# 32-by-32 block transposes on the vector engine in place of TensorE's transposes, in an mLSTM with two dense layers

## The chip, the cores and the metric

The kernel runs on one core of a Trainium2 chip. The metric is the device time of one execution in microseconds, lower being better; the time of a kernel is the median of its runs. Engines are named as in the profile: PE (TensorE), PEld (its weight loads), DVE (VectorE), ACT (ScalarE), POOL (GpSimd), SP (the queue that issues most transfers).

## The reference

A gated recurrence (mLSTM) over 768 steps for 4 batches and 8 heads of width 40 gives 3072 rows of 320 features; two dense layers follow.

```python
for t in range(S):                                   # q, k, v, o_gate: (4, 8, 768, 40)
    m_new = np.maximum(f_gate[:, :, t] + m, i_gate[:, :, t])
    f_stab = np.exp(f_gate[:, :, t] + m - m_new)
    i_stab = np.exp(i_gate[:, :, t] - m_new)
    C = f_stab[..., None, None] * C + i_stab[..., None, None] * np.einsum('bhd,bhe->bhde', vt, kt)
    n = f_stab[..., None] * n + i_stab[..., None] * kt
    y[:, :, t] = sigmoid(o) * np.einsum('bhde,bhe->bhd', C, qt) / max(|n . qt|, 1)
x = y as (3072, 320)
x = relu(x @ w_in)**2 @ w_out                        # layer 1: 320 -> 2048 -> 320
return elu(x @ w_in2) @ w_out2                       # layer 2: 320 -> 2048 -> 320
```

## The kernel before

The 3072 rows are 24 tiles of 128 rows; tile g is chunk g // 4 of batch g % 4. Three tiles make a block (T = 3), so each layer has 8 blocks, and a block goes through the 2048 hidden features in 16 slices (NF = 16). One slice of one block is a **step** t, 256 in all: steps 0 to 127 are layer 1 (blocks 0 to 7), steps 128 to 255 layer 2 (blocks 8 to 15). j is the slice within its block.

A step on PE is `first_product(t)`, 8 matmuls that give the hidden slice in a PSUM bank `hps[t % 2]`, then whatever attention work is due, then `second_product(t - 3)`, 9 matmuls that add an older slice's part of the output to `acc`. Numbers are split into a high and a low part (`xth`/`xtl`, `ghi`/`glo`, `win`, `wout`) and multiplied as fp32r. `first_product(t)` waits for `g_ready` of step t - 2, since it overwrites that step's bank.

Between the two products the slice is activated. In layer 1 ACT makes the relu (L551) and its square `ghi` (L554), DVE the exact square (L777), POOL `glo` (L428). In layer 2 DVE takes the minimum with 0 (L799), ACT its exponential (L592), DVE puts the two together (L802, this sends `g_ready`), ACT makes `ghi` (L597), POOL `glo` (L436). Each engine works through its own queue strictly in the order in which the program was written.

The dense products need a tile with features on the partitions, so every tile is transposed once for each layer, 3 transposes of 128 by 128 on PE. For layer 1 `x1_transposed(g)` turns the attention's result `x1` of tile g into the bank `A2`, at the step that `transposed_at` gives: 5 steps after the tile's scores (`tile_at(t, 5)`). For layer 2 `x2_transposed` turns tile i of `x2`, the first layer's output, into `A0`, `A1` or `A2` at the slices `X2_STEPS = (7, 9, 11)` of blocks 7 to 14, for the block after. POOL first makes a copy of the tile's last 64 features twice side by side (`copy_rest`, L378). In both cases ACT then copies the bank to `xth` (`x_hi`, L484), and DVE subtracts that from the bank to give `xtl` (`x_lo`, L685), which sends `xt_ready`; the block's first product waits for it.

Attention work of tiles 3 to 23 lies between the products of layer 1. Tile g's scores come at step `start_of(g)`, three tiles in 16 steps, and DVE has for each the products with the scores (L633), the reciprocal of the gate (L622), the low part of k (L618), the state (L644, L647), the sum with the state's share (L655), and `finish` (L664 to L680), which leaves the tile in `x1[g % 2]`. In block 7 there is no attention left; ACT, DVE and POOL instead split the second layer's weights, DVE with `split_lo` (L692, L694) in each step.

Of the kernel before, what the change touches and what calls it, by code (L numbers as in the profile page):

```python
# [21 lines left out]
T = 3  # L22
# [19 lines left out]
SPARE = 6  # L42
X2_STEPS = (7, 9, 11)

# [21 lines left out]
def transposed_at(t):  # L66

    return 2 * T - 1 if t == NF - 1 else tile_at(t, 5) if t != NF else None


def mlstm_two_dense_layers(nc, gates_ends, gates_inner, qk, q_trios, kvo, w_all, m_dram, out):
    with ExitStack() as ctx:
# [6 lines left out]
        def f32(ap):  # L79
# [26 lines left out]
        x1 = [sb(f"x1_{i}", [P, 3 * P]) for i in range(2)]  # L106
        x2_rest = [sb(f"x2_rest_{i}", [P, 2, REM]) for i in range(2)]
        ident = sb("ident", [P, P])
# [3 lines left out]
        last = sb("last", [P, B, H])  # L112
        m0 = sb("m0", [P, 2])

# [26 lines left out]
            "diag_ready inter_ps inter_ready intra_ps hsum_ready den_neg den_max den_ready rden_ready gated_ready "  # L141
            "x_ready rest_ready xt_ps xth_ready xt_ready h_ps relu_ready hneg_ready e_ready g_ready ghi_ready "
            "glo_ready g_used acc_free win_hi win_lo win_lo_first wout_hi wout_lo out_done_0 out_done_1 out_done_2").split()
# [194 lines left out]
        def _(pool):  # L338
# [35 lines left out]

            def copy_rest(i):
                pool.wait_ge(s["acc_free"], i + 1)
                wait(pool, "xt_ps", TILES + i - 1)
                nc.gpsimd.tensor_copy(x2_rest[i % 2][:], x2[:, i, 2 * P:DM].unsqueeze(1).broadcast_to([P, 2, REM]))\  # L378
                    .then_inc(s["rest_ready"], 1)

            def split_out_lo(n):
# [27 lines left out]
            for block in range(2 * BLOCKS):  # L409
                for j in range(NF):  # L410
# [23 lines left out]
                    else:  # L434
# [3 lines left out]
                        if block == BLOCKS and j < LAG + 1:  # L438
                            split_out_lo(2 * NF - LAG - 1 + j)
                    if BLOCKS - 1 <= block < 2 * BLOCKS - 1 and j + 2 in X2_STEPS:  # L440
                        copy_rest(T * (block + 1 - BLOCKS) + X2_STEPS.index(j + 2))

        @program.scalar
        def _(act):
# [100 lines left out]
            for block in range(2 * BLOCKS):  # L545
                for j in range(NF):
                    t = NF * block + j
                    if block < BLOCKS:
# [12 lines left out]
                        if g is not None:  # L561
                            x_hi(g, (g // T) % 2, g % T, A2)
                        g = tile_at(t, -5)
# [18 lines left out]
                        if block == BLOCKS - 1:  # L582
                            if j >= 1:
                                split_hi(NF + j - 1)
                            if j >= LAG + 1:
                                split_out_hi(NF + j - LAG - 1)
                            if j in X2_STEPS:
                                w = X2_STEPS.index(j)
                                x_hi(TILES + w, 0, w, (A0, A1, A2)[w])
                    else:  # L590
# [11 lines left out]
                        if block < 2 * BLOCKS - 1 and j in X2_STEPS:  # L602
                            w = X2_STEPS.index(j)
                            x_hi(T * (block + 1) + w, (block + 1) % 2, w, (A0, A1, A2)[w])
            empty_acc(2 * BLOCKS - 1)

        @program.vector
        def _(dve):
# [49 lines left out]
            def finish(g):  # L658
# [15 lines left out]
                dve.wait_ge(s["gated_ready"], g + 1)  # L674
                wait(dve, "xt_ps", g - 1)
                x = x1[g % 2]
# [84 lines left out]
            for block in range(2 * BLOCKS):  # L761
                for j in range(NF):
                    t = NF * block + j
                    if block < BLOCKS:
# [20 lines left out]
                        if g is not None:  # L785
                            x_lo(g, (g // T) % 2, g % T, A2)
                        g = tile_at(t, 0)
                        if g is not None:
                            weigh(g)
                        if block == BLOCKS - 1:  # L790
                            if j >= 1:
                                split_lo(NF + j - 1)
                            if j in X2_STEPS:
                                w = X2_STEPS.index(j)
                                x_lo(TILES + w, 0, w, (A0, A1, A2)[w])
                    else:
# [7 lines left out]
                        if block == BLOCKS and j == 0:  # L804
                            split_lo(2 * NF - 1)
                        if block < 2 * BLOCKS - 1 and j in X2_STEPS:
                            w = X2_STEPS.index(j)
                            x_lo(T * (block + 1) + w, (block + 1) % 2, w, (A0, A1, A2)[w])

        @program.tensor  # L810
        def _(pe):
# [19 lines left out]
            def state_added(g):  # L831
# [3 lines left out]
                if g == 0:  # L835
                    pe.wait_ge(s["a_col_ready"], 2)
                elif g <= T:
                    pe.wait_ge(s["state_ready"], g)
                else:
                    pe.wait_ge(s["xt_ready"], g)  # L840
                for h in range(H):
# [22 lines left out]

            def transposed(src, rest, bank):
                for kk in range(2):
                    nc.tensor.transpose(bank[:, kk * P:(kk + 1) * P], src[:, kk * P:(kk + 1) * P], ident[:])  # L867
                nc.tensor.transpose(bank[:, 2 * P:3 * P], rest, ident[:]).then_inc(s["xt_ps"], 1)  # L868

            def x1_transposed(g):  # L870
                pe.wait_ge(s["x_ready"], g + 1)
                if g == 0:
                    pe.wait_ge(s["p_ready"], 1)
                elif g < T:
                    pe.wait_ge(s["xt_ready"], g)
                else:
                    pe.wait_ge(s["state_ready"], to_state(g + 1))
                transposed(x1[g % 2], x1[g % 2][:, 2 * P:3 * P], x_bank(g))

            def x2_transposed(i, w):  # L880
                pe.wait_ge(s["acc_free"], i + 1)
                pe.wait_ge(s["rest_ready"], i + 1)
                pe.wait_ge(s["xt_ready"], TILES + i - T + 1)
                if i < T:
                    pe.wait_ge(s["den_ready"], TILES)
                transposed(x2[:, i, :], x2_rest[i % 2][:].rearrange("p a n -> p (a n)"), (A0, A1, A2)[w])

# [70 lines left out]
            for block in range(2 * BLOCKS):  # L958
                for j in range(NF):
# [18 lines left out]
                    if g is not None:  # L978
                        within(g)
                    if BLOCKS - 1 <= block < 2 * BLOCKS - 1 and j in X2_STEPS:  # L980
                        w = X2_STEPS.index(j)
                        x2_transposed(T * (block + 1 - BLOCKS) + w, w)
                    if t >= LAG and j > 0:
# [48 lines left out]
```

## Time and profile before

| | |
|---|---|
| time, median of 3 runs | 850.2 us (846.85 to 851.44) |
| the profiled execution: its time | 848.54 us |
| its span, first to last instruction | 846.6 us |
| PE busy | 834.1 us, 99% of the span |
| DVE busy | 478.1 us, 56% |
| ACT busy | 441.2 us, 52% |
| POOL busy | 405.3 us, 48% |
| mean granted TensorE clock | 0.982 |

Shares are of the span; the busy time of PE is that of pipelined matmuls with modelled ends. The clock is a share of full speed, 2.4 GHz.

### The profile page before, as it was taken

To read this page: it belongs to the slowest core of one execution; us is meant where nothing else is said; L and a number is where in the kernel's file an instruction comes from. 1 tells how busy PE (TensorE), PEld (TensorE's weight loads), DVE (VectorE), ACT (ScalarE), POOL (GpSimd) and SP (SyncE) were. 2 spreads that over 40 slices of the span, in tenths; PEclk is the share of its full clock that TensorE was granted. 3 is DMA by queue.
4 is the path that set the end of the run, shared out by engine and by line. 5 is a ranking of instruction groups with operands and counts; after the bars stand their busy time and mean duration, and the time that the engine had idled before them with its cause. 6 is when DMAs were issued, how large, how long until landed. Compare 5 with 4: busy or idle time off the path is not lost.

```text
span 846.6 us, 15096 instructions
## 1 busy us (share of the span) xinstructions
PE 834.1 (99%) x5568; PEld 821.4 (97%) x5568; DVE 478.1 (56%) x823; ACT 441.2 (52%) x960; POOL 405.3 (48%) x419
## 2 busy tenths in 40 slices
PE   8999999999999999999999999999999999999998
PEld 7888999999999999999999999999999999999998
DVE  5898676665674766655637844344444344444442
ACT  4676564655655655566436554444444444444443
POOL 2697554654554645545436653333334343333332
PEclk6599999999999999999999999999999999999999
DMA  8774543453553444435132300000000000000000
GB/s 248 237 213 123 164 117 107 107 130 89 148 156 91 124 117 108 107 107 146 43 103 69 103 1 2 24 1 24 1 24 1 24 1 24 1 17 9 1 24 24
DMA packets 28257, 66.94 MB, mean 79 GB/s; under 512 B 9400, under 2 KB 15384, under 8 KB 25624
## 3 DMA queue, kind: packets, MB, share of 16 engines
q1 hardware_dynamic: 27608, 64.54, 27.0%
q10 hardware_dynamic: 576, 1.44, 0.5%
q8 instruction: 44, 0.72, 0.4%
q14 instruction: 29, 0.24, 0.1%
HBM read 60.87 MB, written 4.03 MB: 77 GB/s over the span
## 4 chain that ended last, share of the span: by engine, by line
PE 91%; DVE 4%; DMA 1%; issue 1%; POOL 1%; ACT 1%; SPq 0%; DVEq 0%; POOLq 0%
PE hps L937 41%; PE acc L951 39%; PE att L862 4%; PE att L827 2%; PE att L853 2%; PE att L842 1%; PE att L867 1%; DMA raw<-in_qk 1%; DVE gate L622 1%; DVE win L694 1%; PE att L868 1%; POOL wout L384 0%; PE acc L827 0%; DMA m_rows<-x 0%; DVE wts L633 0%
## 5 line engine op out<-in xcount | busy, mean ns | idle before, releaser
L937 PE MATMUL hps<-xth,win 128*128 128x384 f32 x1280 | 349.9, 338 | 1.4 <-DVE hact L802 1.0
L951 PE MATMUL acc<-wout,ghi 128*128 128x320 f32 x1536 | 347.4, 313 | 0.0
L937 PE MATMUL hps<-xtl,win 128*128 128x384 f32 x768 | 259.5, 338 | 0.0
L951 PEld LDWEIGHTS acc<-wout,ghi 128*128 128x128 f32 x1536 | 257.7, 188 | 0.4 <-POOL glo L436 0.3
L951 PE MATMUL acc<-wout,glo 128*128 128x320 f32 x768 | 237.3, 309 | 0.0
L436 POOL TENSOR_TENSOR glo<-hact,ghi 128x384 fp32r<-128x384 f32 x128 | 130.3, 1018 | 218.2 <-ACT ghi L597 218.2
L937 PEld LDWEIGHTS hps<-xth,win 128*128 128x128 f32 x1280 | 229.1, 188 | 2.1 <-issue 2.0
L428 POOL TENSOR_TENSOR glo<-hact,ghi 128x384 fp32r<-128x384 f32 x128 | 132.5, 1036 | 192.1 <-DVE hact L777 191.9
L551 ACT ACTIVATE hact<-hps 128x384 f32<-128x384 f32 x128 | 62.7, 490 | 165.7 <-PE hps L937 165.6
L937 PEld LDWEIGHTS hps<-xtl,win 128*128 128x128 f32 x768 | 144.6, 188 | 0.0
L951 PEld LDWEIGHTS acc<-wout,glo 128*128 128x128 f32 x768 | 144.0, 188 | 0.0
L592 ACT ACTIVATE hact<-hact 128x384 f32<-128x384 f32 x128 | 67.3, 526 | 132.3 <-DVE hact L799 132.3
L777 DVE SCALAR_TENSOR_TENSOR hact<-hps,hact 128x384 f32<-128x384 f32 x128 | 70.5, 552 | 111.1 <-ACT hact L551 108.6
L799 DVE TENSOR_SCALAR hact<-hps 128x384 f32<-128x384 f32 x128 | 71.1, 555 | 104.0 <-PE hps L937 104.0
L802 DVE SCALAR_TENSOR_TENSOR hact<-hact,hps 128x384 f32<-128x384 f32 x128 | 71.0, 554 | 76.6 <-ACT hact L592 76.6
L597 ACT ACTIVATE ghi<-hact 128x384 fp32r<-128x384 f32 x128 | 67.3, 526 | 74.5 <-DVE hact L802 74.5
L554 ACT ACTIVATE ghi<-hact 128x384 fp32r<-128x384 f32 x128 | 67.2, 525 | 4.0
L474 ACT ACTIVATE wts<-wts,a_col 128x128 f32<-128x128 f32 x192 | 60.5, 388 | 4.1 <-DMA wts<-m_rows 4.1
L622 DVE RECIPROCAL gate<-gate 128x320 f32<-128x320 f32 x24 | 51.4, 2142 | 0.1
L342 POOL TENSOR_TENSOR q<-raw,q 40x512 fp32r<-40x512 f32 x40 | 50.7, 1286 | 0.0
L685 DVE TENSOR_TENSOR xtl<-att,xth 128x384 fp32r<-128x384 f32 x48 | 26.8, 557 | 29.6 <-ACT xth L484 29.4
L862 PEld LDWEIGHTS att<-kvo,wts 128*128 128x128 f32 x336 | 42.0, 198 | 0.2 <-issue 0.2
(136 smaller groups left out, 696.2 us busy)
## 6 DMA issues: line engine op xcount, KB each, us to landing
raw<-in_qk SPq DMA_DIRECT2D x20, 960.0 KB, 7.2
wts<-m_rows SPq DMA_DIRECT2D x24, 512.0 KB, 8.6
kvo<-in_kvo SPq DMA_DIRECT2D x21, 484.0 KB, 7.9
x<-in_w_all SPq DMA_DIRECT2D x12, 352.0 KB, 6.8
wts<-in_w_all SPq DMA_DIRECT2D x12, 352.0 KB, 2.9
q_of_three<-in_q_trios SPq DMA_DIRECT2D x20, 180.0 KB, 2.7
out_x<-hsum SPq DMA_DIRECT2D x16, 160.0 KB, 1.9
x<-in_w_all ACTq DMA_DIRECT2D x4, 352.0 KB, 6.8
```

Source lines behind the costliest of these rows:

```text
L428: nc.gpsimd.tensor_tensor(glo[t % GR][:], gfull[t % 2], f32(ghi[t % GR][:]), ALU.subtract)\
L436: nc.gpsimd.tensor_tensor(glo[t % GR][:], gfull[t % 2], f32(ghi[t % GR][:]), ALU.subtract)\
L551: nc.scalar.activation(relu[t % 2], hps[t % 2][:, 0:NT], ACT.Relu).then_inc(s["relu_ready"], 1)
L554: nc.scalar.activation(ghi[t % GR][:], relu[t % 2], ACT.Square).then_inc(s["ghi_ready"], 1)
L592: nc.scalar.activation(relu[t % 2], relu[t % 2], ACT.Exp).then_inc(s["e_ready"], 1)
L597: nc.scalar.activation(ghi[t % GR][:], gfull[t % 2], ACT.Copy).then_inc(s["ghi_ready"], 1)
L777: nc.vector.scalar_tensor_tensor(out=gfull[t % 2], in0=hps[t % 2][:, 0:NT], scalar=0.0, in1=relu[t % 2], op0=ALU.max, op1=ALU.mult).then_i ...
L799: nc.vector.tensor_scalar(relu[t % 2], hps[t % 2][:, 0:NT], 0.0, None, ALU.min).then_inc(s["hneg_ready"], 1)
L802: nc.vector.scalar_tensor_tensor(out=gfull[t % 2], in0=relu[t % 2], scalar=-1.0, in1=hps[t % 2][:, 0:NT], op0=ALU.add, op1=ALU.max).then_i ...
L862: last = nc.tensor.matmul(bank[:, h * E:(h + 1) * E], wts[g % 3][:, h, :], v_of(g)[:, h, :], start=True, stop=True)
L937: last = nc.tensor.matmul(hps[t % 2][:, 0:NT], win[:, j, w, :], x[:, kk, :], start=(i == 0), stop=(i == len(parts) - 1))
L951: last = nc.tensor.matmul(acc[u][:, 0:DM], g[t % GR][:, cols], wout[:, j, w, :], start=(j == 0 and i == 0), stop=(j == NF - 1 and i == 2))
```

## The change

The tiles from 6 on (block 2's tiles, which are made while block 1 runs) and all 24 tiles of layer 2 are transposed by DVE, out of SBUF and into SBUF. DVE transposes squares of 32 by 32; `turned` takes 32 rows of a tile (`a`, one of four groups of partitions) and moves every fourth square of them to the partitions of one group `q`. For a tile of `x1` (384 columns with its copied rest) that is 4 instructions for each of 4 row groups, 16 in one step, at `TURNED = 4` steps after the tile's scores, into a new buffer `x1_turned`. For a tile of `x2` (320 columns) it is 6 instructions for a row group, one row group in each step from slice 2 to 13, into `x1[i % 2]`, which are free by then. `X2_STEPS` becomes (6, 10, 14): there ACT copies (`x2_hi`) and DVE subtracts (`x2_lo`) from SBUF where both read PSUM before. PE loses 126 transposes (3 for each of 42 tiles), POOL 24 copies.

```diff
-X2_STEPS = (7, 9, 11)
+X2_STEPS = (6, 10, 14)
+TURNED = 4
...
+def turned_at(t):
+    g = tile_at(t, TURNED)
+    return g if g is not None and g >= 2 * T else None
...
+            def x2_hi(i, par, u):
+                act.wait_ge(s["xt_ps"], TILES + i + 1)
+                nc.scalar.activation(xth[par][:, :, u * P:(u + 1) * P], x1[i % 2][:].rearrange("d (k t) -> d k t", t=P), ACT.Copy)\
+                    .then_inc(s["xth_ready"], 1)
...
+            def turned(src, dst, a):
+                rows = src[a * 32:(a + 1) * 32, :].rearrange("t (b f) -> t b f", f=32)
+                blocks = dst.rearrange("f (k t) -> f k t", t=P)[:, :, a * 32:(a + 1) * 32]
+                for q in range(4):
+                    n = len(range(q, src.shape[1] // 32, 4))
+                    last = nc.vector.transpose(blocks[q * 32:(q + 1) * 32, 0:n], rows[:, q::4])
+                    if n < 3:
+                        last = nc.vector.transpose(blocks[q * 32:(q + 1) * 32, 2], rows[:, 6 + q])
+                return last
+
+            def x2_turned(i, a):
+                dve.wait_ge(s["acc_free"], i + 1)
+                last = turned(x2[:, i, :], x1[i % 2][:], a)
+                if a == 3:
+                    last.then_inc(s["xt_ps"], 1)
+
+            def x2_lo(i, par, u):
+                dve.wait_ge(s["xth_ready"], TILES + i + 1)
+                cols = slice(u * P, (u + 1) * P)
+                nc.vector.tensor_tensor(xtl[par][:, :, cols], x1[i % 2][:].rearrange("d (k t) -> d k t", t=P),
+                                        f32(xth[par][:, :, cols]), ALU.subtract).then_inc(s["xt_ready"], 1)
...
                         g = transposed_at(t)
                         if g is not None:
-                            x_lo(g, (g // T) % 2, g % T, A2)
+                            x_lo(g, (g // T) % 2, g % T, A2 if g < 2 * T else x1_turned)
+                        g = turned_at(t)
+                        if g is not None:
+                            dve.wait_ge(s["x_ready"], g + 1)
+                            for a in range(4):
+                                last = turned(x1[g % 2][:], x1_turned[:], a)
+                            last.then_inc(s["xt_ps"], 1)
...
+                        if block < 2 * BLOCKS - 1 and 0 <= j - 2 < 4 * T:
+                            x2_turned(T * (block + 1 - BLOCKS) + (j - 2) // 4, (j - 2) % 4)
                         if block < 2 * BLOCKS - 1 and j in X2_STEPS:
                             w = X2_STEPS.index(j)
-                            x_lo(T * (block + 1) + w, (block + 1) % 2, w, (A0, A1, A2)[w])
+                            x2_lo(T * (block + 1 - BLOCKS) + w, (block + 1) % 2, w)
...
-            def x2_transposed(i, w):
...
-                transposed(x2[:, i, :], x2_rest[i % 2][:].rearrange("p a n -> p (a n)"), (A0, A1, A2)[w])
...
                     g = transposed_at(t)
-                    if g is not None:
+                    if g is not None and g < 2 * T:
                         x1_transposed(g)
```

On DVE at the end of block 14 (layer 2) the queue reads before, L799 and L802 being the two halves of a step and L685 the low part of a tile:

```order
L685 TENSOR_TENSOR xtl<-att,xth 128x3x128
L799 TENSOR_SCALAR hact<-hps 128x384
L802 SCALAR_TENSOR_TENSOR hact<-hact,hps 128x384
L799 TENSOR_SCALAR hact<-hps 128x384
L802 SCALAR_TENSOR_TENSOR hact<-hact,hps 128x384
```

and at the same place of the changed kernel, where L834 and L837 are the two halves, L699 and L701 the transposes (`x_1` is the buffer `x1[1]`, `x` is `x2`), and L713 the low part:

```order
L834 TENSOR_SCALAR hact<-hps 128x384
L837 SCALAR_TENSOR_TENSOR hact<-hact,hps 128x384
L699 STREAM_TRANSPOSE x_1<-x 32x3x32 x2
L699 STREAM_TRANSPOSE x_1<-x 32x2x32
L701 STREAM_TRANSPOSE x_1<-x 32x32
L699 STREAM_TRANSPOSE x_1<-x 32x2x32
L701 STREAM_TRANSPOSE x_1<-x 32x32
L834 TENSOR_SCALAR hact<-hps 128x384
L837 SCALAR_TENSOR_TENSOR hact<-hact,hps 128x384
L713 TENSOR_TENSOR xtl<-x_1,xth 128x3x128
```

Six transposes stand behind the second half of each of 12 steps, ahead of the next step's first half, and the low part has come later in the block.

In layer 1 the DVE queue of the changed kernel reads, between the end of `finish` of one tile (L685 is its copy now) and the scores' products of the next (L637), with L805 as a step's square and L690 the low part:

```order
L685 COPY x_1<-x_1 128x64
L805 SCALAR_TENSOR_TENSOR hact<-hps,hact 128x384
L699 STREAM_TRANSPOSE x_turned<-x_1 32x3x32 x16
L805 SCALAR_TENSOR_TENSOR hact<-hps,hact 128x384
L690 TENSOR_TENSOR xtl<-x_turned,xth 128x3x128
L637 TENSOR_TENSOR wts<-wts,att 128x512 x2
```

Before, the same place had nothing between the two squares; the 16 transposes of a tile stand there in one run.

## Rows read from the trace of the kernel before

**Rows 1.** The page: PE's busy line, and the chain that ended last.
```profile
PE 834.1 (99%) x5568; PEld 821.4 (97%) x5568; DVE 478.1 (56%) x823; ACT 441.2 (52%) x960; POOL 405.3 (48%) x419
PE 91%; DVE 4%; DMA 1%; issue 1%; POOL 1%; ACT 1%; SPq 0%; DVEq 0%; POOLq 0%
```

**Rows 2.** Waits of PE: who for whom, us in total, times, longest.
```profile
PE hps L937 <- DVE hact L802: 1.0, 1, 1.0
PE hps L937 <- DVE hact L777: 0.3, 1, 0.3
```

**Rows 3.** Timeline of DVE, blocks 10, 11 and 15: start, duration, instruction, [idle before].
```profile
576.08 0.56 DVE L799 TENSOR_SCALAR hact<-hps 128x384 f32<-128x384 f32 x1 [2.34 <-PE hps L937]
577.70 0.55 DVE L799 TENSOR_SCALAR hact<-hps 128x384 f32<-128x384 f32 x1
580.20 0.56 DVE L799 TENSOR_SCALAR hact<-hps 128x384 f32<-128x384 f32 x1 [0.79 <-PE hps L937]
...
620.63 0.56 DVE L799 TENSOR_SCALAR hact<-hps 128x384 f32<-128x384 f32 x1 [2.34 <-PE hps L937]
...
802.93 0.56 DVE L799 TENSOR_SCALAR hact<-hps 128x384 f32<-128x384 f32 x1 [0.79 <-PE hps L937]
...
838.38 0.56 DVE L799 TENSOR_SCALAR hact<-hps 128x384 f32<-128x384 f32 x1 [1.02 <-PE hps L937]
```

**Rows 4.** Timeline of all engines in block 11, steps with and without transposes.
```profile
639.53 0.56 DVE L802 SCALAR_TENSOR_TENSOR hact<-hact,hps 128x384 f32<-128x384 f32 x1 [0.59 <-ACT hact L592]
640.72 1.01 POOL L436 TENSOR_TENSOR glo<-hact,ghi 128x384 fp32r<-128x384 f32 x1 [1.72 <-ACT ghi L597]
641.06 0.56 DVE L685 TENSOR_TENSOR xtl<-att,xth 128x384 fp32r<-128x384 f32 x1 [0.97 <-ACT xth L484]
...
645.59 0.51 PE L937 MATMUL hps<-xth,win 128*128 128x384 f32 x2
...
648.44 0.56 DVE L802 SCALAR_TENSOR_TENSOR hact<-hact,hps 128x384 f32<-128x384 f32 x1 [0.59 <-ACT hact L592]
...
651.36 0.51 PE L937 MATMUL hps<-xth,win 128*128 128x384 f32 x2
```

**Rows 5.** Groups by line: most of PE's transposes; busy us, mean ns, idle before.
```profile
L867 PE MATMUL att<-ident,x 128*128 128x128 f32 x96 | 19.1, 282 | 3.0 <-DVE x L680 1.9 <-DVE xtl L685 1.0
```

**Rows 6.** Timeline of DVE, the first 37 us: short instructions next to each other.
```profile
6.54 0.42 DVE L698 TENSOR_TENSOR_SCAN x<-xth,x 128x128 f32<-128x128 f32 x1 [1.63 <-DMA x<-in_gates_inner]
...
11.08 0.55 DVE L725 TENSOR_TENSOR_SCAN hact<-hact 1x192 f32<-1x192 f32 x1
...
14.47 0.29 DVE L736 TENSOR_SCALAR x<-x,m 128x128 f32<-128x128 f32 x1
14.79 0.28 DVE L737 TENSOR_SCALAR x<-x,m 32x128 f32<-32x128 f32 x1
...
36.17 0.28 DVE L754 COPY int_col<-acc 128x128 f32<-128x128 f32 x1
36.36 0.18 DVE L755 COPY int_col<-acc 128x32 f32<-128x32 f32 x1
36.46 0.27 DVE L756 COPY decay<-acc 40x128 f32<-40x128 f32 x1
```

**Rows 7.** Timeline of DVE, block 3: the squares around a tile's end.
```profile
244.91 0.56 DVE L777 SCALAR_TENSOR_TENSOR hact<-hps,hact 128x384 f32<-128x384 f32 x1
247.64 0.56 DVE L777 SCALAR_TENSOR_TENSOR hact<-hps,hact 128x384 f32<-128x384 f32 x1 [2.17 <-ACT hact L551]
...
251.57 0.56 DVE L777 SCALAR_TENSOR_TENSOR hact<-hps,hact 128x384 f32<-128x384 f32 x1 [1.24 <-ACT hact L551]
```

**Rows 8.** Timeline of DVE, block 7: one step with the second layer's weights.
```profile
468.43 0.55 DVE L777 SCALAR_TENSOR_TENSOR hact<-hps,hact 128x384 f32<-128x384 f32 x1
468.99 0.42 DVE L692 TENSOR_TENSOR win<-wts,win 128x256 fp32r<-128x256 f32 x1
469.45 0.98 DVE L694 TENSOR_TENSOR win<-wts,win 64x128 fp32r<-64x128 f32 x1
```

More of the change, by code:

```diff
@@ L106, in mlstm_two_dense_layers @@
         x1 = [sb(f"x1_{i}", [P, 3 * P]) for i in range(2)]
-        x2_rest = [sb(f"x2_rest_{i}", [P, 2, REM]) for i in range(2)]
+        x1_turned = sb("x1_turned", [P, 3 * P])
         ident = sb("ident", [P, P])
@@ L112, in mlstm_two_dense_layers @@
         last = sb("last", [P, B, H])
-        m0 = sb("m0", [P, 2])
+        m0 = hact[:, 2, 0:2]
         x2_flat = x2[:].rearrange("p t d -> p (t d)")
@@ L141, in mlstm_two_dense_layers @@
             "diag_ready inter_ps inter_ready intra_ps hsum_ready den_neg den_max den_ready rden_ready gated_ready "
-            "x_ready rest_ready xt_ps xth_ready xt_ready h_ps relu_ready hneg_ready e_ready g_ready ghi_ready "
+            "x_ready xt_ps xth_ready xt_ready h_ps relu_ready hneg_ready e_ready g_ready ghi_ready "
             "glo_ready g_used acc_free win_hi win_lo win_lo_first wout_hi wout_lo out_done_0 out_done_1 out_done_2").split()
@@ L373, in split_lo @@
                 pool.wait_ge(s["win_lo_first"], 2 * n + 2)
[L375 to L379, printed above, removed]
             def split_out_lo(n):
@@ L439, in _ @@
                             split_out_lo(2 * NF - LAG - 1 + j)
-                    if BLOCKS - 1 <= block < 2 * BLOCKS - 1 and j + 2 in X2_STEPS:
-                        copy_rest(T * (block + 1 - BLOCKS) + X2_STEPS.index(j + 2))
         @program.scalar
@@ L561, in _ @@
                         if g is not None:
-                            x_hi(g, (g // T) % 2, g % T, A2)
+                            x_hi(g, (g // T) % 2, g % T, A2 if g < 2 * T else x1_turned)
                         g = tile_at(t, -5)
@@ L588, in _ @@
                                 w = X2_STEPS.index(j)
-                                x_hi(TILES + w, 0, w, (A0, A1, A2)[w])
+                                x2_hi(w, 0, w)
                     else:
@@ L603, in _ @@
                             w = X2_STEPS.index(j)
-                            x_hi(T * (block + 1) + w, (block + 1) % 2, w, (A0, A1, A2)[w])
+                            x2_hi(T * (block + 1 - BLOCKS) + w, (block + 1) % 2, w)
             empty_acc(2 * BLOCKS - 1)
@@ L674, in finish @@
                 dve.wait_ge(s["gated_ready"], g + 1)
-                wait(dve, "xt_ps", g - 1)
+                if g - 2 < 2 * T:
+                    wait(dve, "xt_ps", g - 1)
                 x = x1[g % 2]
@@ L792, in _ @@
                                 split_lo(NF + j - 1)
+                            if 0 <= j - 2 < 4 * T:
+                                x2_turned((j - 2) // 4, (j - 2) % 4)
                             if j in X2_STEPS:
-                                w = X2_STEPS.index(j)
-                                x_lo(TILES + w, 0, w, (A0, A1, A2)[w])
+                                x2_lo(X2_STEPS.index(j), 0, X2_STEPS.index(j))
                     else:
@@ L839, in state_added @@
                 else:
-                    pe.wait_ge(s["xt_ready"], g)
+                    pe.wait_ge(s["xt_ready"], min(g, 2 * T))
+                    pe.wait_ge(s["state_ready"], g)
                 for h in range(H):
@@ L863, in within @@
                 last.then_inc(s["intra_ps"], 1)
[L865 to L868, printed above, removed]
             def x1_transposed(g):
@@ L877, in x1_transposed @@
                     pe.wait_ge(s["state_ready"], to_state(g + 1))
-                transposed(x1[g % 2], x1[g % 2][:, 2 * P:3 * P], x_bank(g))
-            def x2_transposed(i, w):
[L881 to L885, printed above, removed]
-                transposed(x2[:, i, :], x2_rest[i % 2][:].rearrange("p a n -> p (a n)"), (A0, A1, A2)[w])
+                x, bank = x1[g % 2], x_bank(g)
+                for kk in range(3):
+                    last = nc.tensor.transpose(bank[:, kk * P:(kk + 1) * P], x[:, kk * P:(kk + 1) * P], ident[:])
+                last.then_inc(s["xt_ps"], 1)
             def keep_warm(products):
@@ L979, in _ @@
                         within(g)
-                    if BLOCKS - 1 <= block < 2 * BLOCKS - 1 and j in X2_STEPS:
-                        w = X2_STEPS.index(j)
-                        x2_transposed(T * (block + 1 - BLOCKS) + w, w)
                     if t >= LAG and j > 0:
```

## The prediction, made before the changed kernel ran

> **What bounds the kernel now.** I read the page first: PE is busy for 99% of the span and makes up 91% of the chain that ended last [rows 1]. The waits of PE say the same from the other side: in 256 steps its products waited once for a second half of DVE and once for a square, 1.3 us together [rows 2]. So a matmul that goes away is worth its whole place in PE's queue, as long as DVE keeps up. How near DVE is to that decides this case; its 56% says little, for in layer 2 it idles between its own two halves, and nothing else in its queue can fill that.
>
> A step of layer 2 without transposes lasts (838.38 - 802.93) / 13 = 2.727 us; a block with the transposes of three tiles lasts 620.63 - 576.08 = 44.55 us [rows 3]. Sixteen bare steps are 43.63, so three tiles cost PE 0.92 to 0.95 us, **0.31 us a tile** or about 0.105 a transpose, far under the 282 ns that one is busy [rows 5], since they overlap. DVE's own fastest step stands where it has just been late: 577.70 - 576.08 = **1.62 us** [rows 3]. That is L799, ACT's exponential and L802 end to end. So DVE has 2.73 - 1.62 = 1.1 us a step to give away in layer 2.
>
> **Removed.** 42 tiles lose their transposes on PE: 18 of layer 1, 24 of layer 2; 42 x 0.317 = **13.3 us** at most. POOL's 24 copies had cover (POOL is busy 48%) and count as nothing. ACT's copies stay.
>
> **Added on DVE, the price of a transpose.** The trace has none, so I take it from short instructions [rows 6]. 128 elements take 0.28 us and 32 take 0.18, so 1.04 ns an element above some 0.15: 0.25 for 96 elements, 0.21 for 64, 0.18 for 32. What counts is from start to start, and here the rows show two cases. L754 to L755 to L756, all from partition 0: 0.19 and 0.10 us, the next starts some 0.085 before the last ends. L736 to L737, where the second starts at partition 32: 0.32 on a duration of 0.29, so it waited for the end and 0.03 more. The new instructions write another group of partitions each time q changes. Per row group of an x2 tile (q = 0, 1, 2, 2, 3, 3 with 96, 96, 64, 32, 64, 32 elements) that makes 0.28 + 0.28 + 0.13 + 0.21 + 0.13 + 0.21 = 1.24, the last because the next step's L799 goes back to partition 0; and for three of four row groups L802 too is waited for to its end, 0.58 in place of 0.47, so 0.11 more. On average **1.32 us**. The low bound, with every start overlapped, is 0.16 x 2 + 0.13 x 2 + 0.10 x 2 = 0.78. The high bound takes the rate of the scans, (0.55 - 0.42) / 64 = 2.0 ns an element [rows 6], 0.38 us more over 384 elements: 1.70. I take 1.32, since a transpose has the partition change of L737 and one input like L736 or L754.
>
> The Trainium skill, "VectorE: DVE Perf Modes", section "Two Vector instructions with no wait between them", has this as a rule: a Vector instruction whose input or output starts in another group of 32 partitions than the last one's is held until all earlier ones have finished. L736 to L737 agree. The same page, section "The three transpose paths", gives 311 ns for a 128-column bf16 transpose on VectorE, 0.03 above the row for 128 elements; by that figure, an estimate, a row group costs 0.18 more and the whole change some 17 us more than my sum. Its "Rules for kernel authors" advise TensorE for 128x128.
>
> **Layer 2, blocks 8 to 14.** DVE's queue for one block: 16 x 1.62 = 25.9; 12 row groups x 1.32 = 15.8; three low parts. A low part is 0.48 on its own. Now both inputs are in SBUF, and rows show what that does beside POOL: L694 has 128 elements and takes 0.98 [rows 8] where two thirds of it are waiting while POOL reads. POOL's L436 runs from 1.19 to 2.20 us after the start of L802 [rows 4]; a low part behind six transposes comes at 1.8 and would wait until 2.2: 0.9 each for slices 6 and 10. In slice 14 nothing fills the time until ACT's copy (641.06 - 639.53 = 1.53 after L802's start), then POOL: 2.2. Together 4.0. The sum is **45.7 us**. DVE can't use all of a block: at its start the third step comes 0.79 us after DVE is free [rows 3], since PE may not run further ahead; so 46.5. PE alone would need 43.6. So DVE becomes the bound, and a block lasts 46.5 in place of 44.55: +1.95, seven times **+13.7 us**. The slack doesn't save it. L802 ends at 649.00 and the product that needs it starts at 651.36 [rows 4], 2.36 us, of which 0.31 is a tile's transposes: 2.05. The twelve loaded steps need 2.94 each on 2.73, 2.5 us, and the low parts 1.8 more, above what is there.
>
> **Block 7.** One step of DVE is L777, L692 and L694, 2.0 us from start to start when it never idles (468.43 to 469.45 + 0.98) [rows 8]. L694 already ends on another group, so a row group adds 1.24: 3.24 on 2.73, 12 times 0.51 = 6.1 us of delay, and 2.6 for the low parts. A square needs one pass of DVE, not two, so the slack is some 0.6 more than in layer 2, 2.7. PE loses 6.0, gains 0.95: **+5 us**.
>
> **Layer 1, blocks 1 to 6.** 18 tiles give back 18 x 0.317 = **-5.7 us**. The 16 transposes of a tile take 16 x 0.28 + 0.1 = 4.6 us in one piece, behind the square at 244.91. The next square, due at 247.64, would start at 250.0, 2.4 late, inside the 2.7 of slack; the one due at 251.57 [rows 7] waits behind low part and scores' products, 1 us late. I cost that at nothing; at 2.0 ns an element the piece is 6.2, and each tile costs PE about 1 us. The state's products wait for DVE's earlier update, long over.
>
> **Sum.** -5.7 + 5 + 13.7 = +13.0 us. The profiled execution took 848.5 (846.6 span, 1.9 around it), 1.7 below the median, so **861 us** against it. A row group dearer or cheaper by 0.1 us moves the sum by 12 x 0.1 x 8 = 9.6.
>
> **Cases.**
> 1. DVE is the bound in blocks 7 to 14, row group at 1.2 to 1.5 us: 850 to 878, likeliest 861. Speaks for it: both the partition change and the budget of 1.1 us are in the rows. Chance 0.50.
> 2. The other side: starts overlap in spite of the partition change. At 0.78 a row group DVE needs 25.9 + 9.4 + 4.0 + 0.8 = 40.1 us of a block's 43.6, PE stays the bound, and the full 13.3 come back: 835 to 838. It decides at about 1.1 us a row group, where DVE's queue is as long as PE's. For it: L755 to L756 at 0.10 us; against it: L737, and no pair with a change that overlapped. 0.28.
> 3. Transposes run at the scans' rate, or have a fixed cost of their own. A row group of 1.7 is +4.6 a block more over eight blocks, +36, and layer 1's piece of 6.2 us stalls PE for 18 tiles, up to +15: 885 to 912. Nothing but the absence of a row speaks for it. 0.13.
> 4. Break-even: a row group of 1.1 to 1.2 us, DVE's delay about what the transposes were worth: 846 to 852. 0.09.
>
> What this kernel's measurement can tell from no change is about 0.5%, 4.3 us around 850.2. Case 2 is faster, and case 4 mostly the same; case 1 reaches down to the same side only at its end. Faster 0.29, same 0.10, slower 0.61. Case 1 alone is 850 to 878; to leave out no more than 2 in 10 the range takes in case 2 and goes a little into case 3: 834 to 887.
>
> **What will show it.** In the profile after: a mean start to start of transposes near 0.28 us for 96 elements (0.16 in case 2, 0.35 and more in case 3). Blocks of layer 2 of 46.5 us, PE's first products waiting for L837, and DVE's two halves following each other with no idle before L834 in slices 3 to 13. Blocks 1 to 6 shorter by 0.95 us each; block 7 near 49.5. L713 longer than L685's 0.56 us [rows 4]. Wrong it would be if PE still never waits in layer 2 (case 2), if blocks of layer 1 grew (case 3), or if POOL's reading does not hold L713, which takes 0.9 us off a block.

## The result, and the profile after

The changed kernel takes **867.75 us** (median of 4 runs, 866.04 to 869.85) against 849.9 us of before (4 runs beside it; 850.2 was the median of 3): a ratio of 1.0213, 95% interval 1.0195 to 1.0231. The profiled execution took 866.04 us with a span of 864.3, so 17.7 us of span more than before.

The page of the changed kernel, its first line of busy time and the chain that ended last:

```profile
PE 838.3 (97%) x5442; PEld 810.6 (94%) x5442; DVE 664.5 (77%) x1687; ACT 442.8 (51%) x960; POOL 405.6 (47%) x395
...
PE 61%; DVE 25%; ACT 9%; issue 4%; POOL 1%; DVEq 0%; ACTq 0%; POOLq 0%
```

Against [rows 1] PE has 126 matmuls fewer and is still "busy" 4 us longer; the ends of its matmuls are modelled, and PEld shows the loss better: 821.4 us became 810.6 while the span grew. The chain tells it plainly: 91% PE before, now 61% PE, with 25% on DVE and 9% on ACT, of which 5% is the exponential between DVE's two halves (L596).

The waits of PE, which were 1.3 us on DVE's halves [rows 2] (L965 is the first product, L713 the low part of an x2 tile, L837 and L805 the ends of a slice in layer 2 and 1):

```profile
PE hps L965 <- DVE xtl L713: 6.8, 8, 1.4
PE hps L965 <- DVE hact L837: 6.6, 9, 1.1
PE hps L965 <- DVE hact L805: 2.7, 8, 0.7
```

Most of the waiting shows on PE's weight loads, in the groups of instructions:

```profile
L965 PEld LDWEIGHTS hps<-xth,win 128*128 128x128 f32 x1280 | 226.3, 188 | 33.9 <-DVE hact L837 15.2 <-DVE xtl L713 8.9 <-issue 5.4
```

A step whose second half is followed by transposes is called loaded below. The timeline of DVE at the end of block 10 of the changed kernel, its last loaded step (slice 13), slice 14, 15 and the start of block 11:

```profile
619.63 0.56 DVE L834 TENSOR_SCALAR hact<-hps 128x384 f32<-128x384 f32 x1
620.78 0.55 DVE L837 SCALAR_TENSOR_TENSOR hact<-hact,hps 128x384 f32<-128x384 f32 x1 [0.59 <-ACT hact L596]
621.36 0.81 DVE L699 STREAM_TRANSPOSE x<-x 32x96 f32<-32x96 f32 x3
622.10 0.17 DVE L701 STREAM_TRANSPOSE x<-x 32x32 f32<-32x32 f32 x1
622.28 0.24 DVE L699 STREAM_TRANSPOSE x<-x 32x64 f32<-32x64 f32 x1
622.45 0.17 DVE L701 STREAM_TRANSPOSE x<-x 32x32 f32<-32x32 f32 x1
622.65 0.56 DVE L834 TENSOR_SCALAR hact<-hps 128x384 f32<-128x384 f32 x1
623.80 0.55 DVE L837 SCALAR_TENSOR_TENSOR hact<-hact,hps 128x384 f32<-128x384 f32 x1 [0.59 <-ACT hact L596]
625.36 1.05 DVE L713 TENSOR_TENSOR xtl<-x,xth 128x384 fp32r<-128x384 f32 x1 [1.01 <-ACT xth L483]
626.34 0.55 DVE L834 TENSOR_SCALAR hact<-hps 128x384 f32<-128x384 f32 x1
627.48 0.56 DVE L837 SCALAR_TENSOR_TENSOR hact<-hact,hps 128x384 f32<-128x384 f32 x1 [0.59 <-ACT hact L596]
628.17 0.56 DVE L834 TENSOR_SCALAR hact<-hps 128x384 f32<-128x384 f32 x1
...
629.79 0.56 DVE L834 TENSOR_SCALAR hact<-hps 128x384 f32<-128x384 f32 x1
...
632.52 0.56 DVE L834 TENSOR_SCALAR hact<-hps 128x384 f32<-128x384 f32 x1 [1.02 <-PE hps L965]
```

L834 has no idle before it in the loaded step: DVE never waits for PE there. From L834 to L834 it is 3.02 us, where 2.73 was PE's own step [rows 3]. L837 starts at 620.78 and the next L834 at 622.65, 1.87 against 0.47 without transposes, so this row group costs 1.40. Slice 14 costs 3.69 and 15 1.83. The next block begins at 675.25 in this view, so block 11 lasts 675.25 - 628.17 = 47.08 us where it was 44.55.

Read off the same way (each block from the first instruction that reads its first slice, ACT's relu in layer 1 and DVE's first half in layer 2) the whole difference is: blocks 1 to 6, 0.91 to 0.92 us less each, -5.5; block 7, 49.70 for 44.55, +5.2; block 8, 49.18 for 46.05, +3.1; blocks 9 to 14, 47.02 to 47.08 for 44.55, +15.1. Together +17.9 against 17.7 of span; the first block begins 0.3 us earlier than before, and what follows the start of the last block takes 0.1 more.

### The profile page after: what moved, and what is told of

It is laid out like the page before. It is cut to its first block, busy times and chain, and to the rows that moved or that the text cites. A ratio compares the mean times of both kernels' runs of the same rounds, so it can differ in the third digit from the quotient of the medians.

```text
span 864.3 us, 15615 instructions
## 1 busy us (share of the span) xinstructions
PE 838.3 (97%) x5442; PEld 810.6 (94%) x5442; DVE 664.5 (77%) x1687; ACT 442.8 (51%) x960; POOL 405.6 (47%) x395
## 4 chain that ended last, share of the span: by engine, by line
PE 61%; DVE 25%; ACT 9%; issue 4%; POOL 1%; DVEq 0%; ACTq 0%; POOLq 0%
PE hps L965 27%; PE acc L979 23%; DVE hact L837 5%; DVE hact L834 5%; DVE x L699 5%; ACT hact L596 5%; PE att L900 4%; ACT ghi L601 3%; DVE xtl L713 3%; PE att L864 2%; DVE win L722 2%; DVE x L701 2%; PE att L891 2%; PE att L880 1%; DVE hact L805 1%
## 5 line engine op out<-in xcount | busy, mean ns | idle before, releaser
L965 PE MATMUL hps<-xth,win 128*128 128x384 f32 x1280 | 357.0, 344 | 16.8 <-DVE xtl L713 6.8
L965 PE MATMUL hps<-xtl,win 128*128 128x384 f32 x768 | 259.5, 338 | 0.0
L965 PEld LDWEIGHTS hps<-xth,win 128*128 128x128 f32 x1280 | 226.3, 188 | 33.9 <-DVE hact L837 15.2
L437 POOL TENSOR_TENSOR glo<-hact,ghi 128x384 fp32r<-128x384 f32 x128 | 130.2, 1017 | 240.3 <-ACT ghi L601 240.3
L429 POOL TENSOR_TENSOR glo<-hact,ghi 128x384 fp32r<-128x384 f32 x128 | 139.6, 1091 | 189.3 <-DVE hact L805 189.2
L965 PEld LDWEIGHTS hps<-xtl,win 128*128 128x128 f32 x768 | 144.6, 188 | 0.0
L596 ACT ACTIVATE hact<-hact 128x384 f32<-128x384 f32 x128 | 67.2, 525 | 150.2 <-DVE hact L834 150.2
L837 DVE SCALAR_TENSOR_TENSOR hact<-hact,hps 128x384 f32<-128x384 f32 x128 | 71.0, 554 | 76.1 <-ACT hact L596 76.1
L805 DVE SCALAR_TENSOR_TENSOR hact<-hps,hact 128x384 f32<-128x384 f32 x128 | 69.6, 544 | 42.1 <-ACT hact L555 41.1
L699 DVE STREAM_TRANSPOSE x<-x 32x64 f32<-32x64 f32 (+1 forms) x384 | 97.0, 253 | 6.2
L834 DVE TENSOR_SCALAR hact<-hps 128x384 f32<-128x384 f32 x128 | 71.0, 555 | 22.8 <-PE hps L965 20.7
L699 DVE STREAM_TRANSPOSE x_turned<-x 32x96 f32<-32x96 f32 x288 | 77.5, 269 | 3.6
```

What stands on the lines that cost most here:

```text
L429: nc.gpsimd.tensor_tensor(glo[t % GR][:], gfull[t % 2], f32(ghi[t % GR][:]), ALU.subtract)\
L437: nc.gpsimd.tensor_tensor(glo[t % GR][:], gfull[t % 2], f32(ghi[t % GR][:]), ALU.subtract)\
L596: nc.scalar.activation(relu[t % 2], relu[t % 2], ACT.Exp).then_inc(s["e_ready"], 1)
L699: last = nc.vector.transpose(blocks[q * 32:(q + 1) * 32, 0:n], rows[:, q::4])
L805: nc.vector.scalar_tensor_tensor(out=gfull[t % 2], in0=hps[t % 2][:, 0:NT], scalar=0.0, in1=relu[t % 2], op0=ALU.max, op1=ALU.mult).then_i ...
L834: nc.vector.tensor_scalar(relu[t % 2], hps[t % 2][:, 0:NT], 0.0, None, ALU.min).then_inc(s["hneg_ready"], 1)
```

## Experiments

Each kernel was timed beside runs of the kernel before on the same chip: 1 to 4 together, 5 to 7, and 8 and 9. The experiments are edits of the changed kernel, written so that the layer, the tiles and the target order are numbers at its head.

**1. Only layer 1 on DVE.** The x2 tiles go back to TensorE's transposes at slices 7, 9 and 11.

```diff
-    DVE_TILES[_b] = (0, 1, 2)
+    DVE_TILES[_b] = ()
```

> Only the 18 tiles of layer 1 are transposed by DVE; the 24 of layer 2 go back to TensorE's transposes at slices 7, 9 and 11. Main theory (DVE has room in layer 1 and is the bound only from block 7 on): blocks 1 to 6 last 0.92 us less each as in the changed kernel, block 7 and layer 2 are those of before, so about 844.4 us, 0.6% faster than before. Rival (the vector transposes cost layer 1 something too, which later blocks hide): 850 us or more.

Measured: 841.72 us against 848.32, ratio 0.9917 (0.9903 to 0.9932). Blocks 1 to 4 last 56.52 us for 57.44, block 7 and layer 2 are as before to 0.01 us. The part is a gain by itself, and the rival is out. The timeline of DVE in block 3 of the changed kernel shows why 4.5 us in one piece cost nothing:

```profile
242.50 0.56 DVE L805 SCALAR_TENSOR_TENSOR hact<-hps,hact 128x384 f32<-128x384 f32 x1 [0.74 <-ACT hact L555]
242.97 4.51 DVE L699 STREAM_TRANSPOSE x_turned<-x 32x96 f32<-32x96 f32 x16
247.51 0.56 DVE L805 SCALAR_TENSOR_TENSOR hact<-hps,hact 128x384 f32<-128x384 f32 x1
```

The square behind the transposes is 2.3 us later than a step of 2.73 us would have it, PE needs it only two steps on, and the steps behind have DVE time free.

**2. Only layer 2 on DVE.**

```diff
-L1_ON_DVE = True
+L1_ON_DVE = False
```

> Only the 24 tiles of layer 2 are transposed by DVE, layer 1 as before. Main theory: the whole loss sits here, and the 5.5 us of layer 1's gain go too: about 873 us. Rival (the loss comes from the two layers together, a delay carried from layer 1 into block 7): under 868 us.

Measured: 871.17 us, ratio 1.0276 (1.0254 to 1.0299). Block 7 is 49.71 and block 11 47.03 us, as in the changed kernel, blocks 1 to 4 57.44 as before. The two parts add up, block by block, and nothing is carried from layer 1 into block 7. The rival of a joint effect is out.

**3. The same instructions in another order of target groups.**

```diff
-ORDER = (0, 1, 2, 3)
+ORDER = (1, 2, 3, 0)
...
-                for q in range(4):
+                for q in ORDER:
```

> The same instructions with the same data; inside a row group the target groups of partitions come in the order 1, 2, 3, 0 in place of 0, 1, 2, 3, so that the last transpose ends on partition 0, where the next dense half writes. Main theory (a start on another group of partitions is held until the last instruction has ended): three of four row groups get 0.12 us shorter, 1.1 us a block of layer 2, so about 859 us. Rival (each transpose has its price whatever the partitions): 867 to 868 us, no change.

Measured: 857.75 us, ratio to before 1.0107 (1.0087 to 1.0126), by the two ratios 9 us less than the changed kernel. Blocks 9 to 14 last 45.83 to 45.89 us for 47.05. The timeline of DVE, the end of a row group:

```profile
631.07 0.16 DVE L739 STREAM_TRANSPOSE x<-x 32x32 f32<-32x32 f32 x1
631.24 0.27 DVE L737 STREAM_TRANSPOSE x<-x 32x96 f32<-32x96 f32 x1
631.45 0.51 DVE L873 TENSOR_SCALAR hact<-hps 128x384 f32<-128x384 f32 x1
```

The last transpose writes partitions 0 to 31, as the half behind it does, and that half starts 0.21 us after a transpose of 0.27: an overlap of 0.06. With the old order it starts 0.20 after one of 0.17, 0.03 after its end. A price that does not depend on the partitions is out as the whole story. The changed kernel's own timeline above says the same of two neighbours: at 622.28 a transpose of 64 elements (0.24 us) is followed by one to the same group of partitions 0.17 us later, before it has ended, while the one before it (622.10, 0.17) is followed by one to another group only after its end, 0.18 us later.

**4. All transposes within partitions 0 to 31.** In block 7 and layer 2 source and target stay in the first group; the second layer gets stale data. The edit changes one thing more: the squares are written side by side, where the changed kernel writes them 128 columns apart. Layer 1 is untouched.

```diff
-                last = turned(x2[:, i, :], x1[i % 2][:], a)
+                flat = raw[0:32].rearrange("p u n -> p (u n)")[:, a * 384:(a + 1) * 384]
+                rows = x2[0:32, i, :].rearrange("t (b f) -> t b f", f=32)
...
+                        last = nc.vector.transpose(dst.rearrange("p (n t) -> p n t", t=32) if c > 1 else dst, src)
```

> In block 7 and layer 2 all 24 transposes of a tile read partitions 0 to 31 and write partitions 0 to 31 of a scratch buffer; their number, sizes and places in the queue stay, and the second layer gets stale data. Main theory (held starts are what makes a row group cost more than DVE's 1.1 us of room): start to start falls to 0.16, 0.13 and 0.10 us, a row group to 0.8, PE is the bound again: blocks of 43.6 to 44 us, 841 us in all. Rival (the price is that of a transpose as such): a row group stays at 1.3 to 1.5 us and the time at 866 us or more.

Measured: 835.62 us, ratio 0.9847 (0.9824 to 0.987). Blocks 9 to 14 last 43.60 to 43.61 us, block 7 43.66: PE's own length, and the time is below the 841 us expected. The timeline of DVE, one loaded step:

```profile
620.27 0.56 DVE L885 SCALAR_TENSOR_TENSOR hact<-hact,hps 128x384 f32<-128x384 f32 x1 [0.59 <-ACT hact L634]
620.74 0.86 DVE L752 STREAM_TRANSPOSE raw<-x 32x96 f32<-32x96 f32 x6
621.85 0.56 DVE L882 TENSOR_SCALAR hact<-hps 128x384 f32<-128x384 f32 x1 [0.25 <-PE hps L1027]
```

Six transposes take 0.86 us from first start to last end, where the changed kernel's take 622.62 - 621.36 = 1.26, and DVE idles 0.25 before the next step. So the same number and size of transposes fits if their starts overlap. This is case 2 of the prediction, made by hand. The single instructions are shorter here too, as the groups of instructions of this kernel and of the changed one show, on average 0.24 us for 0.27 at 96 elements:

```profile
L752 DVE STREAM_TRANSPOSE raw<-x 32x96 f32<-32x96 f32 x192 | 40.2, 241 | 0.4
```

```profile
L699 DVE STREAM_TRANSPOSE x<-x 32x96 f32<-32x96 f32 x192 | 51.3, 267 | 3.6
L701 DVE STREAM_TRANSPOSE x<-x 32x32 f32<-32x32 f32 x192 | 31.1, 162 | 0.0
L713 DVE TENSOR_TENSOR xtl<-x,xth 128x384 fp32r<-128x384 f32 x24 | 22.3, 930 | 7.3 <-ACT xth L483 7.0
```

A row group costs 0.55 us less than in the changed kernel (0.79 for 1.34). By an estimate from the single rows some 0.4 of that are starts that no longer wait and 0.15 the shorter instructions, for which the squares written side by side may be the reason as well; no run separates the two. The starts alone would bring 1.34 to about 0.94, below the 1.1 us of room in a step, the shorter instructions alone only to 1.19. So what put the changed kernel on the other side is, in the main, that each start on another group of partitions waits.

**5. The low parts of blocks 8 to 14 on POOL.**

```diff
+            def x2_lo(i, par, u):
+                pool.wait_ge(s["xth_ready"], TILES + i + 1)
+                nc.gpsimd.tensor_tensor(xtl[par][:, :, cols], x1[i % 2][:].rearrange("d (k t) -> d k t", t=P),
+                                        f32(xth[par][:, :, cols]), ALU.subtract).then_inc(s["xt_ready"], 1)
```

> As the changed kernel, but the three low parts of each block of layer 2 (xtl = x1 - xth) are made by POOL, which is busy 17 of 44 us there, and not by DVE; block 7 keeps them on DVE. Main theory (DVE's queue is the length of a block: 25.9 of halves, 16.5 of transposes, 3.5 of low parts, 1.1 idle at its start): 3.5 us leave the queue, a block lasts 43.6 to 44.3, the time is 847 to 850 us. Rival (PE is held by the lateness of single steps and not by the queue's sum, or POOL gets late in its turn): 857 us or more.

Measured: 856.55 us, ratio 1.0091 (1.0069 to 1.0113). A block is 45.72 to 45.75 us: only 1.3 of the 3.7 us that left DVE's queue (3.5 in my expectation) came back. The waits of PE name what took their place, L407 being POOL's low part:

```profile
PE hps L1024 <- POOL xtl L407: 9.2, 7, 1.3
```

and the timeline of POOL shows it in slice 14, behind the slice's own low part of the activations:

```profile
619.43 1.01 POOL L473 TENSOR_TENSOR glo<-hact,ghi 128x384 fp32r<-128x384 f32 x1 [2.00 <-ACT ghi L648]
620.40 1.00 POOL L407 TENSOR_TENSOR xtl<-x,xth 128x384 fp32r<-128x384 f32 x1
```

The next block's first product waits for 621.40, 1.3 us a block. The other 0.8 us of the 2.1 that a block lasts over PE's own length fall mostly in slices 13 to 15, where PE's products start 0.05 to 0.12 us behind the half of DVE that they need. My theory of one sum of DVE's queue was too simple: the length of the queue is one bound, and two dates stand beside it, the block's last low part and the slack of single steps. The rival of my expectation had it right.

**6. Two tiles of three.** Layer 1 on DVE, block 7's tiles by TensorE, blocks 8 to 14 with two on DVE, order 1, 2, 3, 0.

```diff
-    DVE_TILES[_b] = (0, 1, 2)
+    DVE_TILES[_b] = (0, 1) if _b >= BLOCKS else ()
```

> Layer 1 on DVE; layer 2: none of block 7's tiles on DVE, and of blocks 8 to 14 two tiles of three, the third by TensorE; target order 1, 2, 3, 0; low parts on DVE. Main theory: DVE's queue is 25.9 + 8 x 1.27 + 3.5 + 1.1 = 40.7 us of a 43.9 us block, so PE stays the bound and the 14 tiles give their 0.31 us each: about 837 us. Rival (the eight loaded steps in a row use up the slack of 2.05 us and stall PE): 841 us or more.

Measured: 845.82 us, ratio 0.9966 (0.9951 to 0.9982), 9 us over what I expected. Blocks 9 to 14 last 44.78 to 44.80. DVE's total is well below a block, but slices 2 to 9 come in one run: eight steps at 2.86 for 2.73 make 1.0 us of delay, the low part of slice 6 adds 0.8, and slice 10, whose low part has no transposes in front of it and so waits for ACT's copy in the open, lasts 3.64 us, 0.9 too long. That is 2.7 us or a little more on 2.05 of slack, and PE loses 0.85 a block; the third tile's transposes come back to it with 0.3 more. The rival was right again.

**7. All three, spread.** Row groups in slices 0 to 3, 5 to 8, 10 to 13, low parts on POOL.

```diff
-X2_STEPS = (6, 10, 14)
+X2_STEPS = (4, 9, 14)
...
-GROUP_AT = {j: ((j - 2) // 4, (j - 2) % 4) for j in range(2, 14)}
+GROUP_AT = {5 * w + a: (w, a) for w in range(T) for a in range(4)}
```

> Layer 1 on DVE; block 7's tiles by TensorE; all 21 tiles of blocks 8 to 14 on DVE in target order 1, 2, 3, 0, their row groups in slices 0 to 3, 5 to 8 and 10 to 13, and the low parts of these blocks on POOL. Main theory: DVE's queue is 25.9 + 15.2 + up to 1.1 = 42.2 us of 43.6, PE is the bound in every block: about 835 us. Rival (a queue that full still stalls PE, or POOL's low part comes too late for the next block): 838 to 845 us.

Measured: 845.44 us, ratio 0.9955 (0.9937 to 0.9973). That misses the 835 us that I expected and lies just above the rival's range. Blocks are 44.36 to 44.39 us. PE now waits for ACT, in its waits and in ACT's timeline at a block's start (L562 empties the accumulators, L643 is the exponential):

```profile
PE acc L1038 <- ACT hsum L562: 3.0, 6, 0.5
```

```profile
622.21 0.53 ACT L643 ACTIVATE hact<-hact 128x384 f32<-128x384 f32 x1 [1.18 <-DVE hact L882]
622.64 0.75 ACT L562 ACTIVATE hsum<-acc 128x320 f32<-128x320 f32 x2
```

The emptying stands behind an exponential that waits 1.18 us for DVE. Transposes in slices 0 to 2 make DVE late there, ACT empties late, and the second product waits for a free accumulator. PE's timeline around this block's start says that this is the whole loss of a block: the wait lies in slice 3, which lasts 3.46 us from product to product (621.13 to 624.59) for 2.73, and the block before ends on time. From the first product of slice 15 to that of the next block it is 4.04 us, as before, so the low part in slice 14 costs nothing here:

```profile
610.17 0.51 PE L1024 MATMUL hps<-xth,win 128*128 128x384 f32 x2
...
614.21 0.58 PE L1024 MATMUL hps<-xth,win 128*128 128x384 f32 x2
...
623.20 0.53 PE L1038 MATMUL acc<-wout,ghi 128*128 128x320 f32 x2 [0.49 <-ACT hsum L562]
```

**8. Row groups in slices 1 to 12,** copies and low parts in slices 5, 9 and 13.

```diff
-X2_STEPS = (4, 9, 14)
+X2_STEPS = (5, 9, 13)
...
-GROUP_AT = {5 * w + a: (w, a) for w in range(T) for a in range(4)}
+GROUP_AT = {4 * w + a + 1: (w, a) for w in range(T) for a in range(4)}
```

> As the spread version (layer 1 on DVE, block 7's tiles by TensorE, blocks 8 to 14 on DVE in target order 1, 2, 3, 0, low parts on POOL), but the row groups stand in slices 1 to 12 in one run and the copies and low parts in slices 5, 9 and 13. Theory: what was left of the loss there were steps late at a block's start, behind which ACT empties the accumulators, and low parts late at its end; DVE's delay is now 0.13 us a loaded step, 1.6 at most, under the slack of 2.05 us, so blocks 9 to 14 last 43.6 to 43.9 us and the whole about 836. Rival (DVE at 42 of 43.6 us can't be hidden in any arrangement): blocks stay at 44.3 us and the whole at 841 to 845.

Measured: **837.25 us** against 849.14, ratio **0.986** (0.9835 to 0.9886). Blocks 9 to 14 last 43.60 to 43.61 us, PE's own length, though DVE runs slices 1 to 12 at 2.85 to 2.90 with hardly any idle. PE's products start 1.9 us after the half of DVE that they need in slice 3 and still 0.3 after it in slice 15: the slack is nearly used up and never gone. This version beats both kernels. By the ratios it also beats run 1 (0.986 for 0.9917), so more than half of the gain is layer 1's and the rest is that of the transposes in layer 2. Its timeline of DVE:

```profile
616.14 0.52 DVE L747 STREAM_TRANSPOSE x<-x 32x96 f32<-32x96 f32 x2
616.59 0.16 DVE L749 STREAM_TRANSPOSE x<-x 32x32 f32<-32x32 f32 x1
616.76 0.24 DVE L747 STREAM_TRANSPOSE x<-x 32x64 f32<-32x64 f32 x1
616.93 0.16 DVE L749 STREAM_TRANSPOSE x<-x 32x32 f32<-32x32 f32 x1
617.11 0.27 DVE L747 STREAM_TRANSPOSE x<-x 32x96 f32<-32x96 f32 x1
617.31 0.51 DVE L883 TENSOR_SCALAR hact<-hps 128x384 f32<-128x384 f32 x1
```

**9. The same, block 8's tiles by TensorE too.**

```diff
-    DVE_TILES[_b] = (0, 1, 2) if _b >= BLOCKS else ()
+    DVE_TILES[_b] = (0, 1, 2) if _b > BLOCKS else ()
```

> The same with block 8's three tiles by TensorE too, since that block still splits weights of the second layer. Theory: block 8 goes from some 47 us back to the 46.05 of before, the rest as in the version beside it, about 836 us or 1 us less than that one. Rival (block 8's length has nothing to do with where its tiles are transposed): 1 us more than that one.

Measured: 838.18 us, ratio 0.9868 (0.9842 to 0.9894). Block 8 is 46.05 us for 46.47 in run 8, 0.4 less: that shows against the rival that the block's length does depend on where its tiles are transposed, with the sign of the theory and less than half its size. The times can't show it. The median is 0.9 us above run 8's where the theory had 1 us below, and the two intervals overlap; the two profiled executions differ by 2.7 us of span, 3.1 of which lie before block 1, where the kernels are the same.

## Why the prediction was right

I forecast 861 us, slower, range 834 to 887; 867.75 were measured, and case 1 is what happened. Of the 6.7 us between the two, 4.7 are the sum, +13.0 where the span grew by 17.7; the other 2 are the choice to add it to the profiled execution of before, which was 1.7 us below its median. Step by step:

- **PE's price of a tile, 0.317 us.** Blocks 1 to 6 gave back 0.91 to 0.92 for three tiles, 0.306 a tile. Right; the busy 282 ns of a transpose would have said 0.85 a tile.
- **The price of a row group, 1.32 us.** The loaded steps last 2.86 (first row group of a tile) and 2.98 to 3.02 (the others) on a bare 1.62: 1.34 on average. For 96 elements the start to start is 0.28 us, as I had it (16 in 4.51 us in layer 1). The others are right by luck: 0.17 us within a group of partitions where I had 0.13, and 0.17 to 0.18 where I had 0.21 for 32 elements before a change, and the two errors cancel. The reason given, starts held by a change of partitions, was tested by run 4, which removes it (and shortens the instructions somewhat) and brings the ratio from 1.0213 to 0.9847, and by run 3, which removes a part and nothing else. The Trainium skill, "VectorE: DVE Perf Modes", section "Two Vector instructions with no wait between them", has it as a rule that such a start is held until all earlier ones have finished. This trace agrees: a transpose to another group of partitions starts 0.01 us after the end of the last one, one to the same group 0.07 before it. The estimate from the 311 ns of that page of the Trainium skill (section "The three transpose paths") made a row group 1.50 us; 1.34 was measured.
- **Low parts, 4.0 us a block.** Slices 6 and 10 cost 0.83 each over a loaded step, slice 14 2.07: 3.7. The waiting for POOL was real: L713 takes 0.93 on average, and 0.56 in the two slices of block 7 where POOL does nothing beside it. Each of the others starts while an instruction of POOL runs and ends 0.41 us after that one's end. It goes by who starts first: L690 in layer 1, the same shape from SBUF, starts 0.07 us before POOL's L429 and keeps its 0.56, and it is L429 that takes 1.36 us for 1.02. From the timeline of all engines:

```profile
248.07 0.56 DVE L690 TENSOR_TENSOR xtl<-x_turned,xth 128x384 fp32r<-128x384 f32 x1
248.15 1.36 POOL L429 TENSOR_TENSOR glo<-hact,ghi 128x384 fp32r<-128x384 f32 x1 [3.98 <-DVE hact L805]
...
612.31 1.02 POOL L437 TENSOR_TENSOR glo<-hact,ghi 128x384 fp32r<-128x384 f32 x1 [2.01 <-ACT ghi L601]
612.83 0.91 DVE L713 TENSOR_TENSOR xtl<-x,xth 128x384 fp32r<-128x384 f32 x1
```
- **What of a block DVE can't use, 0.79 us. This term was mis-sized.** DVE's halves, row groups and low parts make 45.7 again (0.3 more for the row groups, 0.3 less for the low parts), and the block lasts 47.06. DVE idles 1.02 us at its third step and 0.2 to 0.3 more where a block begins: 1.3. I had taken 0.79 from a row of before. There PE ran the block's first two products one behind the other, 1.41 us from start to start (the first two rows, from the kernel before); now it is 1.62, for the second of them starts at 628.09 in the timeline of PE, just as L837 of slice 15 ends (627.48 + 0.56), and the third comes later by that much:

```profile
619.02 0.51 PE L937 MATMUL hps<-xth,win 128*128 128x384 f32 x2
...
620.43 0.51 PE L937 MATMUL hps<-xth,win 128*128 128x384 f32 x2
```

```profile
626.47 0.62 PE L965 MATMUL hps<-xth,win 128*128 128x384 f32 x2 [0.79 <-DVE xtl L713]
...
628.09 0.62 PE L965 MATMUL hps<-xth,win 128*128 128x384 f32 x2
```

The first of them had waited 0.79 us for L713. That is 0.5 us a block over 6 blocks, 3.4 with the rounding of the rest.
- **Block 8 as its neighbours, +1.95. Too small:** it lost 3.1. In my sum it was one of seven like the others, but DVE still splits weights in its first step and is never idle before a first half, and the slack is smaller from the start: PE's product of slice 4 begins 1.3 us after the half of DVE that it needs, where in block 10 it is 2.1.
- **Block 7, +5.** Measured +5.15. The sum came out and its parts did not, which is luck. A loaded step lasts 3.18 to 3.24 us where I had 3.24. The low parts in slices 6 and 10 take 0.56 and cost 0.48 each, no waiting for POOL, and the one in slice 14 takes 1.10 and costs 1.0: 2.0 where I had 2.6. Against that slice 2 lasts 3.98 us, since DVE waits 1.39 there for ACT's half of the weights before its transposes. The timeline of DVE in block 7:

```profile
456.61 0.56 DVE L713 TENSOR_TENSOR xtl<-x,xth 128x384 fp32r<-128x384 f32 x1
457.09 0.55 DVE L805 SCALAR_TENSOR_TENSOR hact<-hps,hact 128x384 f32<-128x384 f32 x1
...
460.27 0.56 DVE L805 SCALAR_TENSOR_TENSOR hact<-hps,hact 128x384 f32<-128x384 f32 x1
```
- **Layer 1's 4.6 us in one piece, at no cost.** 4.51 us, and no cost: run 1.

The sum missed by 4.7 us in 850: some 3.4 in that idle time, 1.2 in block 8. The other side of the prediction, case 2, was the alternative to weigh: its point of decision, about 1.1 us a row group, is borne out by run 4 at 0.8 (PE bound) and by run 3 at some 1.24 (DVE bound still). It holds for low parts on DVE: in run 8 a row group still costs 1.24 and PE is the bound.

One thing the prediction lacked: that the loss could be undone with the transposes left on DVE. Run 8 does it with three things together: a target order that ends where the next instruction writes, low parts on POOL, and row groups that spare the first slice and the last three. The order by itself gave 9 us of the changed kernel's loss back (run 3) and the low parts on POOL by themselves 10 (run 5, by the ratios); that all three are needed was not tried. Run 7 has the first two, and its blocks are 0.75 us longer than run 8's, all of it at their start.

## What to carry to other kernels

When work moves from the bound engine to one that looks half idle, measure that engine's shortest step, chain and waits included, and compare the room with the price from start to start; its busy share says little. On DVE that price depends on whether consecutive instructions start on the same group of partitions (here the next one starts 0.07 us before the last one's end if they do, and 0.01 to 0.03 after it if not), so put those that do next to each other and end where the next one begins. Then look at each date that the loaded engine must keep, not only at its sum: here the accumulators' emptying at a block's start cost 0.75 us a block (run 7) and the last low part at its end 1.3 (run 5), with time to spare in DVE's queue.

## What the runs showed of the hardware

- Transposes of 32x32 blocks of fp32 on DVE take about as long as the short instructions of [rows 6] (0.18 us for 32 elements, 0.28 for 128): 0.162, 0.238 and 0.267 us for 32, 64 and 96 elements a partition as they stand in the changed kernel, and six of them in 0.86 us when they stay in one group of partitions and write side by side (run 4).
- In run 4 the transposes are shorter by themselves too, not only closer together: 0.241 for 0.267 us at 96 elements and 0.190 for 0.238 at 64, but 0.157 for 0.162 at 32. I had expected the starts to move and the durations to stay. Whether the partitions or the squares written side by side do it stays open.
- Of a DVE instruction with both inputs in SBUF and one of POOL, the one that starts first keeps its time and the other waits: L713 takes 0.56 us alone, and 0.90 to 1.10 where POOL was first; POOL's L429 takes 1.36 for 1.02 where DVE's L690 was first.
- In run 8 twelve loaded steps of DVE in a row, each 0.13 us longer than PE's, left a block at 43.60 us, its length in run 4: a delay of 1.6 us, under the slack of 2.05, costs nothing.
